# The second feed-forward layer in 6 blocks of 384 tokens, with activations stationary for its output

## The edit

The second layer works 6 blocks of 384 tokens. Its `products` keep the weights stationary and move 384 tokens. Its `outputs` take 128 tokens of the hidden activations as the stationary operand and move the 512 columns of an output weight piece, so that a block has three output banks, with tokens on partitions. They are copied as 512 columns each (the third in two halves, on VectorE) and stored by token, straight into the output's layout. In a block of the second layer there were 16 x (12 + 12) matmuls of 288 columns; there are now 16 x 12 of 384 and 16 x 9 of 512. The first layer's work is the same; the buffers of the second layer's input take over the space of the first layer's and of the attention. The size of a DMA scratch area is set to 2048.

```diff
@@ constants
+TB2 = 384
+NB2 = TOKENS // TB2
+ALL = NB + NB2
+TT = TB2 // 128
@@ PSUM
-        pre_ps = (gate_ps, val_ps)
-        y2_ps = [[bank(m)[:, 0:TB] for m in banks] for banks in ((6, 7, 2, 3), (0, 1, 2, 3))]
+        pre_ps = (bank(4)[:, 0:TB2], bank(5)[:, 0:TB2])
+        y2_ps = [[bank(m) for m in banks] for banks in ((6, 7, 2), (0, 1, 3))]
@@ SBUF
+        y1_sb = y_sb[:, 0:KC * TB].rearrange("p (k s) -> p k s", k=KC)
+        y2_sb = y_sb[:, :].rearrange("p (t f) -> p t f", t=TT)
...
+        x2_hi = [sb("x2_hi_even", [128, KC, TB2], F32R), x2_hi_odd]
+        x2_lo = [sb("x2_lo_even", [128, KC, TB2], F32R), x2_lo_odd]
+        x_raw = sb("x_raw", [128, KC, TB2])
@@ loads and stores
+            def store_y2(j):
+                sp.wait_ge(y02_copied, 2 * j + 2 * NB + 6)
+                sp.wait_ge(y13_copied, 2 * j + 2 * NB + 6)
+                sp.dma_start(out[bass.ds(TB2 * j, TB2), :].rearrange("(t p) f -> p t f", p=128), y2_sb).then_inc(y_stored, 16)
...
-            sp.wait_ge(y_stored, 16 * 2)
+            sp.wait_ge(y_stored, 16 * 3)
             load_x(0)
@@ scalar: copies of a block (vector: the third bank, in two halves)
+            def copy_out2(j, steps, banks):
+                act.wait_ge(h_used, steps + 2)
+                act.wait_ge(y_stored, 16 * j + 16)
+                for m in (0, 1):
+                    nc.scalar.copy(y2_sb[:, m, :], banks[m]).then_inc(y02_copied, 1)
@@ tensor
+            def outputs2(c, j, s, banks, last_block=False):
+                if c == 0:
+                    pe.wait_ge(y02_copied, 2 * j + 2 * NB + 2)
+                    pe.wait_ge(y13_copied, 2 * j + 2 * NB + 2)
+                piece = 2 * c + 1
+                pe.wait_ge(w_ready, P1 + piece + 1)
+                pe.wait_ge(h_lo_ready, s + 1)
+                for m in range(TT):
+                    if c == 0 and m == 2:
+                        pe.wait_ge(y02_copied, 2 * j + 2 * NB + 4)
+                        pe.wait_ge(y13_copied, 2 * j + 2 * NB + 4)
+                    for n, (w, low) in enumerate(PARTS):
+                        mm = nc.tensor.matmul(banks[m], (h_lo if low else h_hi)[c % 2][:, 128 * m:128 * m + 128], w[:, piece, :],
+                                              start=(c == 0 and n == 0), stop=(c == C2 - 1 and n == len(PARTS) - 1))
+                    if last_block and m < TT - 1:
+                        mm.then_inc(bank_ready, 1)
+                mm.then_inc(bank_ready if last_block else h_used, 1)
@@ host
-    nc = bacc.Bacc("TRN2", target_bir_lowering=False, num_devices=1)
+    nc = bacc.Bacc("TRN2", target_bir_lowering=False, num_devices=1, dynamic_dma_scratch_size=2048)
-    out = nc.dram_tensor("out_t", (KC, 128, TOKENS), F32, kind="ExternalOutput").ap()
+    out = nc.dram_tensor("out", (TOKENS, DM), F32, kind="ExternalOutput").ap()
```

More of the change, by code:

```diff
@@ L100, in build @@
         w_raw = sb("w_raw", [128, STAGES, PIECE])
[L101 to L104, removed]
+        with ExitStack() as first_x:
+            x_hi = [sb(f"x_hi{r}", [128, KC, TB], F32R, where=first_x) for r in range(2)]
+            x_lo = [sb(f"x_lo{r}", [128, KC, TB], F32R, where=first_x) for r in range(2)]
+        with ExitStack() as second_x:
+            x2_hi_odd = sb("x2_hi_odd", [128, KC, TB2], F32R, where=second_x)
+            x2_lo_odd = sb("x2_lo_odd", [128, KC, TB2], F32R, where=second_x)
+        sb("x_space", [128, 4 * KC * TB])
+        h_hi = [sb(f"h_hi{r}", [128, TB2], F32R) for r in range(2)]
+        h_lo = [sb(f"h_lo{r}", [128, TB2], F32R) for r in range(2)]
         alpha_sb = sb("alpha_sb", [128, C2])
@@ L110, in build @@
             probs_t_alone = sb("probs_t_alone", [KW, 2, COLS_T], where=alone)
-        gated = sb("gated", [128, TB])
-        hidden = [sb(f"hidden{r}", [128, TB]) for r in range(2)]
-        y_sb = sb("y_sb", [128, KC, TB])
+        gated = sb("gated", [128, TB2])
+        hidden = [sb(f"hidden{r}", [128, TB2]) for r in range(2)]
+        y_sb = sb("y_sb", [128, KC * TB2])
+        y1_sb = y_sb[:, 0:KC * TB].rearrange("p (k s) -> p k s", k=KC)
+        y2_sb = y_sb[:, :].rearrange("p (t f) -> p t f", t=TT)
         with ExitStack() as att:
@@ L188, in build @@
         bank_ready = sem("bank_ready")
-        last_copied = [sem(f"last_copied{m}") for m in range(KC)]
+        last_copied = [sem(f"last_copied{m}") for m in range(TT)]
         y02_copied = sem("y02_copied")
@@ L207, in second_layer @@
         def second_layer(eng, token_block):
-            with eng.Fori(0, HALVES) as i:
+            with eng.Fori(0, NB2 // 2) as i:
                 for half in range(2):
@@ L323, in _ @@
             load_x(1)
-            with sp.Fori(0, NB - 2) as j:
-                store_y(j + NB, out, j)
+            with sp.Fori(0, NB2 - 2) as j:
+                store_y2(j)
                 sp.wait_ge(x_lo_ready, KC * j + KC * (NB + 2))
                 load_x(j + 2)
-            store_y(2 * NB - 2, out, NB - 2)
-            for m in range(KC):
+            store_y2(NB2 - 2)
+            for m in range(TT):
                 sp.wait_ge(last_copied[m], 1)
-                sp.dma_start(out[m, :, TB * (NB - 1):], y_sb[:, m, :]).then_inc(y_stored, 16)
-            sp.wait_ge(y_stored, 16 * (2 * NB + KC))
+                sp.dma_start(out[TB2 * (NB2 - 1) + 128 * m:TB2 * (NB2 - 1) + 128 * m + 128, :], y2_sb[:, m, :]).then_inc(y_stored, 16)
+            sp.wait_ge(y_stored, 16 * (ALL + TT))
         @block.gpsimd
@@ L455, in copy_out @@
                 for m in (2, 0):
-                    nc.scalar.copy(y_sb[:, m, :], banks[m]).then_inc(y02_copied, 1)
+                    nc.scalar.copy(y1_sb[:, m, :], banks[m]).then_inc(y02_copied, 1)
+            def copy_out2(j, steps, banks):
[3 more added lines that the diff above has]
+                    nc.scalar.copy(y2_sb[:, m, :], banks[m]).then_inc(y02_copied, 1)
             def first_weights_hi(j):
@@ L468, in weights_hi, with high_part @@
                 nc.scalar.copy(w_hi[:, j, :], w2_raw[:, j % STAGES2, :]).then_inc(w_hi_copied, 1)
-            def high_part(s, r):
+            def high_part(s, r, width):
                 act.wait_ge(hidden_ready, s + 2)
                 act.wait_ge(h_used, s + 1)
-                nc.scalar.copy(h_hi[r][:, :], hidden[r][:, :]).then_inc(h_hi_ready, 1)
+                nc.scalar.copy(h_hi[r][:, 0:width], hidden[r][:, 0:width]).then_inc(h_hi_ready, 1)
             def attention(a, half, p):
@@ L486, in split_loaded_x_hi @@
                 act.wait_ge(x_in, 16 * j + 16)
-                nc.scalar.copy(x_hi[half][:, k, :], x_raw[:, k, :]).then_inc(x_hi_ready, 1)
+                nc.scalar.copy(x2_hi[half][:, k, :], x_raw[:, k, :]).then_inc(x_hi_ready, 1)
             def first_block(i, half):
@@ L496, in first_block @@
                         act.wait_ge(hidden_ready, s + 1)
-                        nc.scalar.activation(gated[:, :], gate_ps, ACT.Tanh, scale=0.5).then_inc(tanh_ready, 1)
+                        nc.scalar.activation(gated[:, 0:TB], gate_ps, ACT.Tanh, scale=0.5).then_inc(tanh_ready, 1)
                     if p % 3 == 0 and c:
-                        high_part(s - 1, (c - 1) % 2)
+                        high_part(s - 1, (c - 1) % 2, TB)
                     if p == 3 and (half or isinstance(i, int)):
@@ L535, in second_block @@
                     if 6 <= c < 6 + KC and half:
-                        with act.If(i < HALVES - 1):
+                        with act.If(i < NB2 // 2 - 1):
                             split_loaded_x_hi(j + 1, 0, c - 6)
@@ L542, in _ @@
             second_layer(act, second_block)
-            act.wait_ge(y_stored, 16 * 2 * NB)
+            act.wait_ge(y_stored, 16 * ALL)
             for m in (0, 2):
                 act.wait_ge(bank_ready, m + 1)
-                nc.scalar.copy(y_sb[:, m, :], y2_ps[1][m]).then_inc(last_copied[m], 1)
+                nc.scalar.copy(y2_sb[:, m, :], y2_ps[1][m]).then_inc(last_copied[m], 1)
         @block.vector
@@ L627, in copy_out, with copy_out2 @@
                 for m in (3, 1):
-                    nc.vector.tensor_copy(y_sb[:, m, :], banks[m]).then_inc(y13_copied, 1)
+                    nc.vector.tensor_copy(y1_sb[:, m, :], banks[m]).then_inc(y13_copied, 1)
+            def copy_out2(j, steps, banks):
+                dve.wait_ge(h_used, steps + 2)
+                dve.wait_ge(y_stored, 16 * j + 16)
+                for cols in (slice(0, DM // 2), slice(DM // 2, DM)):
+                    nc.vector.tensor_copy(y2_sb[:, 2, cols], banks[2][:, cols]).then_inc(y13_copied, 1)
             def both(stage, k):
@@ L702, in first_block @@
                         dve.wait_ge(gated_ready, s + 2)
-                        nc.vector.scalar_tensor_tensor(out=hidden[r][:, :], in0=gated[:, :], scalar=0.5, in1=val_ps,
+                        nc.vector.scalar_tensor_tensor(out=hidden[r][:, 0:TB], in0=gated[:, 0:TB], scalar=0.5, in1=val_ps,
                                                        op0=ALU.mult, op1=ALU.mult).then_inc(hidden_ready, 1)
```

(27 more changed lines are left out.)

63 lines of the change are left out of this document (28 added, 35 removed).

## The program it belongs to

```python
def _moe_ref(x, w_gate, w_val, w_out):          # 512 -> 1536 -> 512
    g = x @ w_gate
    silu = g * (1.0 / (1.0 + np.exp(-g)))
    return (silu * (x @ w_val) @ w_out).astype(np.float32)

def _moe2_ref(x, w_in, w_out, alpha):           # 512 -> 2048 -> 512
    h = x @ w_in
    g = np.maximum(h, 0.0) + alpha * np.minimum(h, 0.0)
    return (g @ w_out).astype(np.float32)

def reference(**kwargs):
    ...
    x = attention output, reshaped to (2304, 512)
    x = _moe_ref(x=x, **moe_kwargs)
    return _moe2_ref(x=x, **moe2_kwargs)
```

## The kernel as it stood

| what | value |
|---|---|
| median of the runs | 1023.46 us |
| profiled execution, span | 1016.8 us |
| PE (matmul) busy | 978.1 us, 96% |
| PEld (weight load) busy | 955.4 us, 94% |
| DVE busy | 588.3 us, 58% |
| ACT busy | 316.0 us, 31% |
| POOL busy | 174.9 us, 17% |
| chain that ended last, PE's share | 91% |
| of it `products` (L845) / `outputs` (L869) | 50% / 34% |
| mean DMA rate | 61 GB/s |

### Its profile

How to read it: one execution, slowest core, us unless ns; L and a number is a source line. 1 busy time by engine, 2 the same in 40 slices (tenths; PEclk the granted TensorE clock), 3 DMA queues, 4 the chain that set the end, 5 groups by cost and what they waited for, 6 DMA issues and landing times.

```text
span 1016.8 us, 21688 instructions
## 1 busy us (share of the span) xinstructions
PE 978.1 (96%) x8000; PEld 955.4 (94%) x8000; DVE 588.3 (58%) x1286; ACT 316.0 (31%) x1111; POOL 174.9 (17%) x229
## 2 busy tenths in 40 slices
PE   4688999999999999999999999999999999999998
PEld 3588899999999899999999999999999999999998
DVE  6878775666666575656664555444444444444444
ACT  4354443434333343434343551111111111111111
POOL 4974410111101010101111870000000000000000
PEclk9999999999999999999999999999999999999999
DMA  8344221121211211211203540000101010101000
GB/s 234 112 150 131 90 83 49 38 90 59 71 60 48 68 58 50 77 54 38 89 19 119 161 122 26 20 29 15 32 13 34 9 37 7 39 3 43 4 19 23
DMA packets 33483, 61.63 MB, mean 61 GB/s; under 512 B 2752, under 2 KB 18304, under 8 KB 33408
## 3 DMA queue, kind: packets, MB, share of 16 engines
q1 hardware_dynamic: 33408, 60.61, 19.2%
HBM read 51.16 MB, written 9.44 MB: 60 GB/s over the span
## 4 chain that ended last, share of the span: by engine, by line
PE 91%; POOL 3%; DMA 2%; issue 1%; DVE 1%; SPq 1%; ACT 0%; DVEq 0%; ACTq 0%
PE ps L845 50%; PE ps L869 34%; POOL w_lo L354 2%; DMA w_raw<-w 2%; PE ps L768 2%; PE ps L804 2%; PE ps L785 1%; POOL w_hi L364 1%; PE ps L810 1%; PE ps L773 1%; PE ps L787 1%; DVE v_d_one L579 1%; SPq L226 0%; POOL probs_early L373 0%; SPq L231 0%
## 5 line engine op out<-in xcount | busy, mean ns | idle before, releaser
L845 PE MATMUL ps<-x_hi,w_hi 128*128 128x288 f32 x1280 | 385.2, 301 | 1.7 <-DVE gated L698 1.7
L845 PE MATMUL ps<-x_lo,w_hi 128*128 128x288 f32 x1280 | 378.3, 296 | 0.0
L845 PE MATMUL ps<-x_hi,w_lo 128*128 128x288 f32 x1280 | 376.8, 294 | 0.0
L869 PE MATMUL ps<-h_hi,w_hi 128*128 128x288 f32 x896 | 266.4, 297 | 5.5 <-DVE h_lo L688 5.5
L869 PE MATMUL ps<-h_hi,w_lo 128*128 128x288 f32 x896 | 263.7, 294 | 0.0
L869 PE MATMUL ps<-h_lo,w_hi 128*128 128x288 f32 x896 | 263.6, 294 | 0.0
L845 PEld LDWEIGHTS ps<-x_hi,w_hi 128*128 128x128 f32 x1280 | 240.4, 188 | 10.4 <-issue 5.6
L845 PEld LDWEIGHTS ps<-x_hi,w_lo 128*128 128x128 f32 x1280 | 241.3, 188 | 0.1
L845 PEld LDWEIGHTS ps<-x_lo,w_hi 128*128 128x128 f32 x1280 | 240.9, 188 | 0.0
L473 ACT CAST h_hi<-hidden 128x288 fp32r<-128x288 f32 x224 | 97.9, 437 | 385.9 <-DVE hidden L725 335.3
L688 DVE TENSOR_TENSOR h_lo<-hidden,h_hi 128x288 fp32r<-128x288 f32 x224 | 129.7, 579 | 106.9 <-ACT h_hi L473 103.6
(11 more groups left out here) (93 smaller groups left out, 751.0 us busy)
## 6 DMA issues: line engine op xcount, KB each, us to landing
w_raw<-w SPq DMA_DIRECT2D x68, 256.0 KB, 2.7
qk<-qk SPq DMA_DIRECT2D x30, 432.0 KB, 3.3
vsrc_one<-vsrc SPq DMA_DIRECT2D x29, 288.0 KB
y_t<-y_sb SPq DMA_DIRECT2D x8, 576.0 KB, 3.4
x_raw<-y_t SPq DMA_DIRECT2D x8, 576.0 KB, 4.5
vwin<-vwin SPq DMA_DIRECT2D x30, 153.0 KB
out_t<-y_sb SPq DMA_DIRECT2D x7, 576.0 KB, 3.4
qk_early<-qk SPq DMA_DIRECT2D x2, 432.0 KB, 7.7
```

The source lines that it names most:

```text
L845: mm = nc.tensor.matmul(out_ps, w[:, piece, 128 * k:128 * k + 128], (x_lo if low else x_hi)[half][:, k, :], start=(k == 0 and n == 0), sto ...
L869: mm = nc.tensor.matmul(banks[m], w[:, piece, 128 * m:128 * m + 128], (h_lo if low else h_hi)[c % 2][:, :], start=(c == 0 and n == 0), sto ...
```

## Measured

The kernel now needs 0.98% less time.

The changed kernel takes 1012.35 us (median of 6 runs, 1010.45 to 1013.8), the kernel before 1020.88 us in its 6 runs (1017.35 to 1024.61). The medians are 8.5 us apart. The ratio on record, estimated from the runs and not from the two medians, is 0.9902 with a 95% interval of 0.9879 to 0.9926: 10 us faster, between 7.6 and 12.4 us. A second set of six runs gave 0.9914 (0.9887 to 0.9940).

A forecast was written before the change was run, and what follows sets the result against it. TensorE was taken to bound the whole second layer, with moving columns unchanged and 1056 matmuls fewer. The sum was 1023.5 - 14 + 0.6 = 1010 us, with a range of 1000 to 1019 us.

The forecast's parts named there:

- The step that was mis-sized: Second layer's matmuls on TensorE: 1056 fewer, each with 13 ns beyond its columns, about 14 us off.
- Weight loads as a rival: Second layer: loads might set the 132.6 ns interval; taken as hidden, at 108 ns for 128 columns; no chance given.
- The chain of a step: Element-wise work of a second-layer step: 1.88 us before, scaled to 2.5 us for 384 columns.
- The longer tail: End of the kernel: larger last copy and store and a slightly longer last chain give 0.6 us back.
- the last 512-column copy: End of the kernel: the last output copy takes about 0.7 us for 0.40 us.

## Looking back

### Why the prediction was right, and what its sum got wrong

The forecast was 1010 us, in a range of 1000 to 1019, with faster by over 1% the likeliest. The kernel took 1012.35 us: in the range and in the direction forecast. The gain is 0.98% by the recorded ratio, where 1.3% was expected; that is just inside "within 1%", which had a chance of 0.26, and not in the likeliest band, which had 0.70, though its interval (0.7 to 1.2%) reaches over the line. In part the time came out close by luck: the forecast started from 1023.46 us, the median of three runs, and over six runs the kernel before has 1020.88. From there the same sum gives 1007.5, 4.9 us under what was measured and not 2.4.

**The main cause: fewer matmuls, each with a cost of its own.** TensorE was busy in the second layer without a break until a wait of under 1 us before its last outputs, before and after, and the number of columns it had to move stayed 884,736. The change cut 3072 matmuls to 2016. In the profiles the second layer went from 410.6 to 401.4 us, 9.2 us less. Each matmul costs some 13 ns or more beyond its columns: at 0.417 ns a column, the estimate from the intervals of 288, 384 and 512 columns, 13.3 ns are left of the 133.3 ns of a 288-column product, and 12.7 of the 119.4 ns of a 256-column matmul. Two runs show that the number of matmuls is what counts. With blocks of 384 tokens alone, 768 matmuls fewer for the same columns, the second layer was 8.2 us shorter than before, 10.6 ns for each. With the 864 output matmuls of the changed kernel cut in two the second layer was 10.9 us longer than in the changed kernel; two pauses of TensorE where the loop begins anew are 3.8 us of that, and the other 7.1 us are 8.2 ns for each matmul added. That run's time of 0.9998 (0.9971 to 1.0025) of the time before therefore overstates the cost of the matmuls. What the 13 ns consist of, no run shows.

**Which half of the change it was.** The larger block alone, 384 tokens with the output weights still stationary, took 0.9895 (0.9866 to 0.9924) of the time before, the same as the whole change, and its second layer was within 1.0 us of the changed kernel's. The orientation alone, in tiles of 96 tokens with blocks of 288, was 60 us slower than before. The prediction counted matmuls and didn't part the two; by its own rule the orientation would have brought 3.8 us (288 matmuls fewer) and brought about 1.0.

**The step that was mis-sized.** The forecast multiplied 1056 matmuls by a fixed 13 ns, 14 us. No row of the kernel before shows these 13 ns: the earlier trace rows give an interval of 132.6 ns and not its parts. The later runs showed 13.3 ns beside an estimated 0.417 ns a column, from 133.3 ns for 288 columns, 173.3 for 384 and 226.7 for 512, so the rest didn't grow with the columns there. Measured were 9.2 us in the second layer. The 13.3 ns of rest was found at other widths too, in some blocks or once a group had settled (120 ns for 256 columns, 173.3 for 384, 226.7 for 512), but in the changed kernel the averages were 174.5 and 229.7 ns: 1152 x 1.2 + 864 x 3.0 ns = 4.0 us more. And the matmuls before cost 132.9 ns on average rather than 133.3, since twelve outputs took 1.590 us where twelve products took 1.600: 1.2 us less to gain. 1056 x 13.3 ns is 14.0; 14.0 - 4.0 - 1.2 is 8.8 us, of the 9.2 measured.

**What the excess is, and isn't.** It isn't contention with the element-wise engines: with VectorE's busy time cut from 24.39 to 11.76 us of 55, nine outputs still took 2.08 us and twelve products 2.10. It isn't the order of the three products, nor does it need activations as the stationary operand: with the output weights stationary, 512 columns took 227.7 ns in one block and 230.1 in the next. It isn't only a change of width between groups: with 512 columns in every matmul of a block, two blocks ran at an even 226.7 ns and two at 230.5. It isn't the set of output banks, nor the place of the code: with the banks in another order and the loop written out, the same blocks kept the longer intervals. It follows every second block, as the input buffers do. But the outputs, which don't read those buffers, get longer intervals with the products; which half has them isn't fixed either, the odd blocks in the changed kernel and the even ones where every matmul had 384, or 512, columns; and no run moved a buffer. What in the alternation does it is open.

**Weight loads as a rival.** The forecast took them as hidden, from five transposes at 76 ns each whose loads came to 0.84 ns a column. By the earlier trace rows, 132.6 ns for 288 columns, 96 moving columns would need at most 44 ns, an estimate. With the 512 columns of an output moved as four times 128, the interval was 110 ns, near the load's pace of 108 that the transposes gave; moved as two times 256, it was 119.4. Had the loads set the 133 ns of 288 columns, 256 columns couldn't have run faster than that. So a load of 128 columns was hidden at 288, and the forecast was right.

**The smaller terms.** The chain of a step was put at 2.5 us and measured 2.25, inside a step of 4.1 to 4.2, so the matmuls waited for it only at the very end, 0.7 us by the starts, against 0.8 before. The longer tail was put at 0.6 us and measured 0.35 (3.66 us from the last matmul's start to the end, against 3.31); the last 512-column copy on ScalarE took 0.58 us where 0.7 was estimated.

### What to carry to other kernels

Where TensorE is busy throughout and the number of columns is given, count matmuls: here each cost 11 to 20 ns beyond its columns at 0.417 ns a column, an estimate from the intervals, for 256 to 512 columns, so wide moving operands pay, and a block size that raised the width everywhere brought 8.2 us where the new orientation added 1.0. Take the rest from intervals of the new width if a trace has them: 13.3 ns was the best case for the wider matmuls, not their average. Check how full the stationary side stays: 96 tokens to a tile, with the blocks of 288, cost 60 us. At 128 moving columns look at the weight load instead; there the pace was 110 ns, where the transposes gave an estimate of 108 for a load, and widths between 128 and 256 weren't run. When a run adds work to count its cost, look in its trace for idle time that the work itself doesn't explain: here two pauses were a third of the difference.

### What the runs showed of the hardware

- 448 moving columns cost 206 to 207 ns in odd blocks, 20 ns over their columns at the estimated 0.417 ns a column, and 202 ns in even ones, 15 to 16 over. In some blocks 384 and 512 columns ran at 173.3 and 226.7 ns, 13.3 over theirs, and 256 columns at 118 to 120 ns, 11 to 13 over.
- The same matmul, with the same operands' shapes, has two paces that last for a whole block and repeat to the nanosecond between profiles: 228.1 and 231.2 ns for 512 columns in the changed kernel (2.05 and 2.08 us for nine).
- Two matmuls in a row with the same stationary tile load it twice: 506 loads for 507 matmuls in 100 us.
- With 288 matmuls added to the loop's code TensorE paused for 1.64 and 1.70 us where the loop began anew, with 864 added for 2.04 and 1.84 us, with no wait listed. After the two pauses of the run with 128 columns the granted clock was 0.50 (801.76 to 805.94 and 1002 to 1005 us), and a 384-column matmul took 320 ns; after those of the run with 256 columns it stayed at 1.00.
- In 512-token blocks 512 columns took at least 226.7 ns on average over a step, each matmul with a load of its own: 440 loads for 441 matmuls between 700 and 800 us.
